# Negated rounding shared by the vector and scalar engines, with all lags one slot shorter

## The edit

VectorE's negated rounding is done by ScalarE for the first 12 slots and for every odd slot after them, and by VectorE for the others; each engine counts on a semaphore of its own. In the slots in which VectorE negates, GpSimd's square waits for that negation instead of for g. The lags of the first output, the second hidden layer, the square and the second output are one slot shorter, and the column sum of the second output weights begins one slot earlier with them.

```diff
-LAG_OUT1 = 5
+LAG_OUT1 = 4
 LAG_NEG = 2
-LAG_HID2 = 14
+LAG_HID2 = 13
 LAG_SQ = LAG_HID2 + 1
-LAG_OUT2 = 16
+LAG_OUT2 = 15
 COLSUM_SLOT = LAG_HID2 - 8
+NEG_ALONE = 12
...
-        gneg_ready, lo_begun = sem("gneg_ready"), sem("lo_begun")
+        gneg_ready, lo_begun = [sem("gneg_by_vector"), sem("gneg_by_scalar")], sem("lo_begun")
...
+        def neg_made(tile, first, j, lag):
+
+            n = first - lag
+            if n < NEG_ALONE:
+                return gneg_ready[1], n + 1
+            done = tile(lag, 0) * (PAIRS // 2) + (j - lag) % PAIRS // 2 + 1
+            if (j - lag) % 2 == 0:
+                return gneg_ready[0], done - NEG_ALONE // 2
+            return gneg_ready[1], done + NEG_ALONE // 2
+
+        def neg_by_scalar(first, j):
+            return first - LAG_NEG < NEG_ALONE or (j - LAG_NEG) % 2 == 1
...
-                    sp.wait_ge(gneg_ready, at(1 - LAG_NEG))
+                    sp.wait_ge(*neg_made(tile, first, j, LAG_NEG))
...
-                    pe.wait_ge(gneg_ready, at(1 - LAG_OUT1))
+                    pe.wait_ge(*neg_made(tile, first, j, LAG_OUT1))
...
                 if p == Q_TURN_SLOT and next_tile:
                     q_take(tile(0, 2), 1 - parity)
+                if runs(first, LAG_NEG) and neg_by_scalar(first, j):
+                    act.wait_ge(g_ready, at(1 - LAG_NEG))
+                    if first >= LAG_NEG + G_BUFS:
+                        act.wait_ge(out1_done, at(1 - LAG_NEG - G_BUFS))
+                    nc.scalar.activation(g_neg[:, (j - LAG_NEG) % G_BUFS, :], ubuf[:, (j - LAG_NEG) % U_BUFS, 1, :], ACT.Copy,
+                                         scale=-1.0).then_inc(gneg_ready[1], 1)
                 if runs(first, 1):
                     q = qbuf[:, (j - 1) % Q_BUFS]
                     act.wait_ge(den1_ready, at(0))
...
-                if runs(first, LAG_NEG):
+                if runs(first, LAG_NEG) and not neg_by_scalar(first, j):
                     gb = (j - LAG_NEG) % G_BUFS
                     dve.wait_ge(g_ready, at(1 - LAG_NEG))
...
-                                            ALU.mult).then_inc(gneg_ready, 1)
+                                            ALU.mult).then_inc(gneg_ready[0], 1)
...
                     pool.wait_ge(relu_ready, at(1 - LAG_SQ))
                     if first <= SLOTS:
-                        pool.wait_ge(g_ready, at(-1))
+                        if neg_by_scalar(first, j):
+                            pool.wait_ge(g_ready, at(-1))
+                        else:
+                            pool.wait_ge(*neg_made(tile, first, j, LAG_NEG))
                     nc.gpsimd.tensor_tensor(r, r, r, ALU.mult).then_inc(sq_ready, 1)
```

## The program it belongs to

```python
def _attn_ref(q, k, v, agents):                  # N = 12480, C = 128, 49 agents
    a2k = sm(agents, k)                          # softmax of the scaled products
    agent_v = a2k @ v
    q2a = sm(q, agents)
    return q2a @ agent_v

def _moe_ref(x, w_in, w_out, a, b):              # 128 -> 2048 -> 128
    h = x @ w_in
    P = a[0] + a[1] * h + a[2] * h**2 + a[3] * h**3
    Q = 1.0 + abs(b[0]) * abs(h) + abs(b[1]) * h**2
    return (P / (Q + 1e-06)) @ w_out

def _moe2_ref(x, w_in, w_out, s, b):
    r = maximum(x @ w_in, 0.0)
    return (s * (r * r) + b) @ w_out
```

## Baseline

| what | value |
|---|---|
| median of 3 runs | 1233.6 us (1231.48 to 1236.11) |
| profiled execution, its own time | 1230.27 us |
| its span in the profile | 1228.4 us |
| TensorE (PE) busy | 1185.9 us, 97% |
| VectorE (DVE) busy | 1134.4 us, 92% |
| ScalarE (ACT) busy | 1046.0 us, 85% |
| GpSimd (POOL) busy | 698.3 us, 57% |
| negated rounding on VectorE, L775 | 208 x 553 ns = 115.1 us |
| exponential on ScalarE, L639, 960 columns | 208 x 1012 ns = 210.5 us |
| square on GpSimd, L853, 960 columns | 208 x 1942 ns = 403.6 us |

### One profiled run, no edit

The page is one execution under the profiler, slowest core; times in us unless marked ns, Lnnn a source line. Parts: engine busy times, 40 slices in busy tenths (PEclk is TensorE's granted clock), DMA queues, the critical chain, the costliest instruction groups (busy, mean ns, idle before and its releaser), DMA issues.

```text
span 1228.4 us, 15742 instructions
## 1 busy us (share of the span) xinstructions
PE 1185.9 (97%) x4609; PEld 807.0 (66%) x4609; DVE 1134.4 (92%) x1241; ACT 1046.0 (85%) x1227; POOL 698.3 (57%) x508
## 2 busy tenths in 40 slices
PE   7877899999999999999999999999999999999998
PEld 2766566666666666666666666666666666666665
DVE  3799999999999999999999999999999999999930
ACT  4587899898899899898898898989998988999943
POOL 0033465566566566656665565665666566566565
PEclk9988999999999999999999999999999999999999
DMA  8854333343343334333343334434343433444330
GB/s 335 326 157 107 94 93 95 99 105 90 96 104 96 92 100 100 91 101 100 88 104 96 88 96 101 99 89 103 96 104 88 104 88 96 104 104 97 93 76 16
DMA packets 68803, 132.41 MB, mean 108 GB/s; under 512 B 7784, under 2 KB 64936, under 8 KB 66856
## 3 DMA queue, kind: packets, MB, share of 16 engines
q0 software_dynamic: 29952, 51.13, 23.4%
q1 hardware_dynamic: 38824, 80.95, 17.4%
HBM read 23.42 MB, written 6.39 MB: 24 GB/s over the span
## 4 chain that ended last, share of the span: by engine, by line
DVE 46%; PE 30%; issue 20%; DMA 1%; POOL 1%; ACT 1%; DVEq 1%; ACTq 0%; SPq 0%; POOLq 0%
DVE work L812 14%; DVE work L782 14%; DVE work L794 13%; PE acc L538 10%; PE acc L480 4%; PE hid L511 2%; PE hid L512 2%; PE hid L510 2%; PE hid L464 2%; PE hid L465 2%; DVE g_neg L775 1%; PE acc L485 1%; PE acc L483 1%; PE acc L482 1%; PE acc L398 1%
## 5 line engine op out<-in xcount | busy, mean ns | idle before, releaser
L853 POOL TENSOR_TENSOR work<-work 128x960 f32<-128x960 f32 x208 | 403.6, 1942 | 175.2 <-DVE work L812 139.8
L538 PE MATMUL acc<-work,wout_sb 128*128 128x480 f32 x832 | 371.1, 569 | 9.8 <-POOL work L853 8.1
L858 POOL DMA_DIRECT2D g_lo<-g_neg x208 | 182.8, 879 | 309.4 <-DMA g_lo<-work 298.8
L631 ACT ACTIVATE work<-work 128x960 f32<-128x960 f32 x208 | 210.7, 1013 | 77.1 <-DVE work L794 76.6
L794 DVE SCALAR_TENSOR_TENSOR work<-work,coef_den 128x960 f32<-128x960 f32 x208 | 262.7, 1263 | 0.0
L812 DVE SCALAR_TENSOR_TENSOR work<-work,coef 128x960 f32<-128x960 f32 x208 | 260.9, 1254 | 1.7 <-ACT work L639 1.7
L787 DVE SCALAR_TENSOR_TENSOR work<-work,coef,hid 128x960 f32<-128x960 f32 x208 | 252.5, 1214 | 6.5
L464 PE MATMUL hid<-q_att,aw_hi 113*128 113x480 f32 x416 | 224.5, 540 | 16.8 <-DVE work L787 16.8
L782 DVE TENSOR_TENSOR work<-work,hid 128x960 f32<-128x960 f32 x208 | 238.4, 1146 | 1.8 <-ACT work L617 1.6
L636 ACT ACTIVATE work<-hid 128x960 f32<-128x960 f32 x208 | 202.3, 973 | 44.0 <-PE hid L512 44.0
L538 PEld LDWEIGHTS acc<-work,wout_sb 128*128 128x128 f32 x832 | 156.7, 189 | 116.3 <-issue 91.6
(11 more groups left out here) (102 smaller groups left out, 1133.0 us busy)
## 6 DMA issues: line engine op xcount, KB each, us to landing
g_lo<-work SPq DMA_DIRECT2D x208, 240.0 KB, 2.2
g_lo<-g_neg POOLq DMA_DIRECT2D x208, 240.0 KB, 3.2
outT<-y_out SPq DMA_DIRECT2D x26, 240.0 KB, 2.0
work<-v SPq DMA_DIRECT2D x6, 1024.0 KB, 7.0
work<-qT SPq DMA_DIRECT2D x12, 480.0 KB, 3.7
work<-kT SPq DMA_DIRECT2D x5, 1024.0 KB, 7.1
w_in_sb<-w_in SPq DMA_DIRECT2D x2, 1024.0 KB, 12.6
wout_sb<-w_out SPq DMA_DIRECT2D x2, 1024.0 KB, 9.9
```

Source lines behind the costliest of these rows:

```text
L538: mm = nc.tensor.matmul(acc2[:, 0:TILE], wout2_sb[:, 2 * po + c, :], rbuf[:, (j - LAG_OUT2) % R_BUFS, c, :], start=(po == 0 and c == 0), s ...
L631: nc.scalar.activation(q, q, ACT.Ln, scale=b1_safe, bias=DEN_BIAS).then_inc(ln_ready, 1)
L853: nc.gpsimd.tensor_tensor(r, r, r, ALU.mult).then_inc(sq_ready, 1)
```

## On the chip

The edit saved 1.4% of the run time.

The changed kernel takes 1216.35 us (median of 4, 1212.95 to 1217.79); the kernel before took 1232.82 us (median of 4, the three of the table above among them). That is 16.5 us faster by the medians, a quotient of 0.9866; the recorded estimate of the ratio, which is not the quotient of the medians, is 0.9856 with a 95% interval of 0.9831 to 0.9881.

The account below looks back on a forecast made before the run. The prediction took TensorE to bound the kernel where the change acts, so relieving VectorE could free only about 9 us. Its terms, 8 + 4 + 4 = 16 us off 1233.6, gave about 1217 us, range 1207 to 1231.

Parts of the forecast that it names:

- The first term: Full slots: relieving VectorE of negations and GpSimd's wait recover 8 us of TensorE's about 9 us idle time.
- The second term: Tail: shorter lags move one slot of second-layer and first-output work into the start, saving 4 us.
- The third term: Start, where VectorE sets the pace: ScalarE takes all first 12 negations, 5 us, of which 4 counted.
- The other side: All 208 slots: ScalarE's waiting negation and late low halves add 0.1 us each, 21 us, about 1254 us; slower 0.12.

## Looking back

### Why the prediction was right, and where it was wrong

The forecast was 1217 us, in three terms: 8 us from TensorE's idle time once VectorE was relieved, 4 us from the shorter lags, 4 us from ScalarE making the first 12 negations. Measured were 1216.35 us, but by other shares. That the sum came out within 1 us is in part luck: GpSimd's wait alone gave 10.0 us by the medians where the prediction had 8 for VectorE's relief and the wait together, the shorter lags 0.4 instead of 4, ScalarE's first 12 negations 6.2 instead of 4, so that the errors cancelled.

**The main cause is GpSimd's wait.** The wait of its square for VectorE's negation, added alone to the kernel before, took the time from 1232.16 to 1222.13 us, 10.0 of the 16.5 us. Taken out of the changed kernel, it cost 9.4 us (1225.74 us). In the kernel before, 11 of VectorE's 208 negations took over 1.7 us. Ten of them lay one loop body of 16 slots apart (86.1 us), or nearly so, and the loop of the kernel runs ten times; in the code's order they are the negations of its first slot. Two of them, from VectorE's timeline of the kernel before:

```profile
487.81 2.02 DVE L775 TENSOR_SCALAR g_neg<-work 128x480 fp32r<-128x480 f32 x1
...
660.05 2.02 DVE L775 TENSOR_SCALAR g_neg<-work 128x480 fp32r<-128x480 f32 x1
```

The one between them, at 573.93 us, begins 0.13 us after the end of VectorE's last step on g (572.59 + 1.21). GpSimd's square, which waits for that same step, begins 0.09 us after it, at 573.89, and is first. In most slots of the loop body the negation follows after 0.03 to 0.04 us (567.57 + 1.22 to 568.82), is first, and takes 0.41 us; then it is the square that is longer, 2.00 instead of 1.78 us, for a start 0.06 us later. In the second slot of the body the negation starts 0.13 us late too, at 580.64, but there the square comes 0.16 us after the step, and the negation is first again. VectorE's timeline of the kernel before, then GpSimd's:

```profile
567.57 1.22 DVE L812 SCALAR_TENSOR_TENSOR work<-work,coef 128x960 f32<-128x960 f32 x1
...
572.59 1.21 DVE L812 SCALAR_TENSOR_TENSOR work<-work,coef 128x960 f32<-128x960 f32 x1
...
579.30 1.21 DVE L812 SCALAR_TENSOR_TENSOR work<-work,coef 128x960 f32<-128x960 f32 x1
580.64 0.41 DVE L775 TENSOR_SCALAR g_neg<-work 128x480 fp32r<-128x480 f32 x1
...
568.88 2.00 POOL L853 TENSOR_TENSOR work<-work 128x960 f32<-128x960 f32 x1 [0.95 <-DVE work L812]
...
580.67 2.02 POOL L853 TENSOR_TENSOR work<-work 128x960 f32<-128x960 f32 x1 [1.04 <-DVE work L812]
```

The Trainium skill has this as a rule (SBUF — State Buffer, section Who interferes with whom): of a VectorE instruction in a two-port mode and a GpSimd one, whichever issues first holds the shared pair for its whole length and the other fully blocks. The trace agrees that the order decides who pays, and nearly in size: from the negation's start at 573.93 to the square's end at 575.67 are 1.74 us, and the 0.28 us behind that are 0.13 us less than the 0.41 us it needs undisturbed.

With the wait the negation at the loop's head is first, and takes 0.41 us although it still begins late. The kernel after, VectorE's timeline and then GpSimd's:

```profile
570.38 1.21 DVE L832 SCALAR_TENSOR_TENSOR work<-work,coef 128x960 f32<-128x960 f32 x1
571.72 0.41 DVE L795 TENSOR_SCALAR g_neg<-work 128x480 fp32r<-128x480 f32 x1
...
572.22 1.78 POOL L876 TENSOR_TENSOR work<-work 128x960 f32<-128x960 f32 x1 [1.11 <-DVE g_neg L795]
```

**VectorE's load was not the limit; ten stalls were.** The prediction held that relieving VectorE of half the negations freed TensorE, and that the collisions were bumps inside that. With the wait kept, the old lags, and all negations after the first 12 back on VectorE, the kernel took 1215.89 us, and VectorE was busy for 98% of the full slots, as before. How the stalls reached TensorE shows in its waits in the kernel before: ten times, 8.1 us in all, its second output waited for GpSimd's square, and each of these waits follows one of the ten long negations, nine of them after 31.7 us and one after 33.8. This is the one that follows the negation at 573.93:

```profile
605.67 1.88 PE L538 MATMUL acc<-work,wout_sb 128*128 128x480 f32 x4 [0.83 <-POOL work L853]
```

With the wait alone there is none of them. That the square is late because of the stall is read from this pairing and from GpSimd's order of work (its squares wait for VectorE's last step on g); the link itself was not tried alone. An estimate says why the stalls were enough. The slot pitch (the time from one second-output matmul to the same one of the next slot, over all full slots) was 5.379 us before and 5.305 us with the wait alone, where TensorE sets the pace. A stall of 2.02 - 0.41 = 1.61 us in every 16 slots is 0.10 us a slot, and 5.379 without it are 5.28, below 5.305.

This sum does not cover the changed kernel without the wait. VectorE has slack there, busy for 95% of the stretches from 200 to 1000 us, and yet the pitch was 5.358 us. Its trace shows another path: behind the stall at 576.03 us ScalarE's negation in the next slot waited 2.11 us for VectorE's last step on g, ScalarE's ReLU of the second layer, which stands behind it, began at 584.13 us, and TensorE's second hidden layer waited for that. That slot of TensorE took 5.69 instead of 5.26 us, half of the 16 x 0.053 = 0.85 us that a loop body lost. From ScalarE's and TensorE's timelines without the wait:

```profile
582.73 0.61 ACT L646 ACTIVATE g_neg<-work 128x480 fp32r<-128x480 f32 x1 [2.11 <-DVE work L832]
...
585.13 0.48 PE L524 MATMUL hid<-x_hi,win_hi 128*128 128x480 f32 x1 [0.17 <-ACT work L656]
```

**The first term was too small.** It took TensorE's idle rows, 8.7 us from 200 to 1000 us, as all that could be won. The pitch fell from 5.379 to 5.305 us where the wait alone was added, which is 0.074 x 190 = 14 us over the full slots, and 800 / 5.379 x 0.074 = 11.0 us of it lies between 200 and 1000 us. So 8 us in this term should have been 14 by the traces, or 10.0 by the medians. The busy row hid 2.3 of the 11.0 us. The Trainium skill warns of this row (Perfetto Trace Analysis, section Identifying the Most-Contended Engine): the busy share of matmuls is not a good measure of how close a kernel is to roofline, because matmuls are pipelined. The trace agrees that the row is inexact: 8.7 of 800 us are 1.1%, the pitch fell by 1.4%, and about 0.3 points lay inside "busy".

**The second term failed.** The prediction gave the shorter lags 4 us, for a tail slot of 4.39 us. The kernel before with nothing but the shorter lags took 0.9997 of its time (0.9979 to 1.0015), and the changed kernel with the old lags 1216.79 us against 1216.35. A slot taken out of the tail goes into the full slots at 5.3 us, which is more than the 4.39 us it took in the tail, and pays only by what the start gets shorter. In the traces of the changed kernel with old and with new lags the tail behind the last full slot went from 1214.5 - 1157.40 = 57.1 to 1214.1 - 1160.47 = 53.6 us, and the start (first hidden matmul to second second-output matmul) from 94.9 to 91.6 us: 3.5 + 3.3 - 5.3 = 1.5 us. Part of the tail's gain was lost to a low half that came late, as this line of the kernel after shows (the next second-output matmul is 5.21 us behind the one before, not 4.38):

```profile
1172.81 0.48 PE L499 MATMUL acc<-g_lo,wout_hi 128*128 128x480 f32 x1 [0.57 <-DMA g_lo<-g_neg]
```

For the shorter lags alone the traces show more than the medians: behind the first hidden matmul the kernel before took 1228.4 - 50.6 = 1177.8 us and the one with the shorter lags 1227.3 - 53.0 = 1174.3, 3.5 us less, but that matmul itself began 2.4 us later.

**The third term was right.** ScalarE making the first 12 negations, beside the wait, brought 1222.13 us down to 1215.89 (on two chips, whose kernels before differ by 0.6 us), and the start from 99.2 to 94.9 us, 4.3 us in the traces. That the difference of the medians is 6.2 us is within what the two intervals leave open.

**The other side did not come.** The prediction's way to a slower kernel was that ScalarE's negation, which waits for VectorE, and low halves with one slot less to arrive add 0.1 us to each slot. ScalarE's negation ahead of the logarithm does hold VectorE up, and at 617 ns it is longer than the 0.5 us that was estimated: in the profile after, VectorE waited 37.3 us for ScalarE ahead of the first multiply and 16.2 us ahead of its last step, where it had waited 1.6 and 1.7. It has that time, since TensorE sets the pace: 200.00 of 200 us busy. For low halves TensorE waited four times, 2.7 us in all.

**Open.** The first hidden matmul began at 50.6 us in the profile before and at 52.8 to 56.0 us in those of the other kernels, though they differ only behind it. Measured from that matmul the wait alone is worth 13.6 us, against 10.0 by the medians. Why the head differs was not tried. Nor is it shown why VectorE's negation starts 0.10 us late in the first two slots of the loop body, and GpSimd's square only in the second.

### What to carry to other kernels

Look for the instruction whose mean is above its usual time and find where its few long ones lie: here 11 of 208 negations, ten of them at the head of the loop body, held the kernel above TensorE's pace. Where two engines hold each other up, let the short instruction go first by a wait that costs nothing on the path, before any work is moved to a third engine: here the wait alone gave 10.0 us, and moving half of the negations beside it nothing. Read an engine's pace as the distance between equal instructions a slot apart, since a busy row near 99% can still hide a wait: here 2.3 of 11.0 us.

### What had not been expected of the hardware

VectorE's negation starts 0.13 us after its predecessor in the first two slots of the loop body, and 0.03 to 0.04 us in the others. In the first slot these 0.10 us turn the order of two engines, and that costs 1.61 us each time; in the second GpSimd starts later too, and nothing is lost. With the turns swapped and no wait, so that ScalarE makes the negation in the first slot of the body, the slot pitch went from 5.358 to 5.309 us.
